# An unused 128-byte tensor ahead of TensorE's moving operands

## What was changed

A tensor of 32 float32 elements for each partition, which nothing reads or writes, is laid in SBUF between the weights and early tensors and the operands of the main loop. Every tensor declared after it starts 128 bytes further on: the moving operands at 192 modulo 256 in place of 64, and with them the working tensors of the other engines (a_split to a_turned, out_stage, turns, angle, gate). The weights, and the tensors of the first stage, x_nat and x_t among them, stay where they are.

```diff
@@ -116,6 +116,7 @@
             wi2 = sb("wi2", [128, F], F32, early)
             wo2 = sb("wo2", [128, FB, C], F32, early)
             wo1_prod = sb("wo1_prod", [128, QB, C], F32, early)
+        lines_between = sb("lines_between", [128, 32])
         relu_hi = sb("relu_hi", [128, 2, 2, TILE], F32R)
         relu_lo = sb("relu_lo", [128, 2, 2, TILE], F32R)
         a_t = sb("a_t", [128, 2, TILE], F32R)
```

## What the kernel has to compute

```python
def mab(q, kv):
    s = scale * (q @ kv.transpose(0, 2, 1))
    a = np.exp(s - s.max(-1, keepdims=True))
    a /= a.sum(-1, keepdims=True) + 1e-09
    return a @ kv
h = mab(I, x)                                   # I: 32 inducing points
x = mab(x, h)
h1 = x @ w_in
x = (np.maximum(h1, 0) + alpha * np.minimum(h1, 0)) @ w_out
h2 = x @ w_in2
return (h2 * np.cos(h2)) @ w_out2
```

## Baseline

| what | value |
|---|---|
| time, median of 3 runs | 992.98 us (992.49 to 993.11) |
| profiled execution: own time | 991.05 us |
| profiled execution: span | 989.3 us |
| mean granted clock of TensorE | 0.998 |
| TensorE matmul busy | 970.1 us, 98%, 4524 instructions |
| TensorE weight load busy | 771.1 us, 78%, 4524 instructions |
| VectorE / ScalarE / GpSimd busy | 786.0 / 792.8 / 522.1 us |
| TensorE's share of the chain that ended last | 93% |

### Its profile

The page is one execution under the profiler, slowest core; times in us unless marked ns, Lnnn a source line. Parts: engine busy times, 40 slices in busy tenths (PEclk is TensorE's granted clock), DMA queues, the critical chain, the costliest instruction groups (busy, mean ns, idle before and its releaser), DMA issues.

```text
span 989.3 us, 14110 instructions
## 1 busy us (share of the span) xinstructions
PE 970.1 (98%) x4524; PEld 771.1 (78%) x4524; DVE 786.0 (79%) x784; ACT 792.8 (80%) x884; POOL 522.1 (53%) x276
## 2 busy tenths in 40 slices
PE   7989999999999999999999999999999999999996
PEld 5657888888788778788787788788888787788885
DVE  5787887887788788788788788788788788788775
ACT  4378887888888888888888888888878888888885
POOL 0474565455554554465455555554555455455565
PEclk9999999999999999999999999999999999999999
DMA  9300001001001001001001001001001001000000
GB/s 331 101 0 11 11 14 21 11 13 21 11 11 21 11 11 21 11 11 21 11 11 21 11 11 21 11 11 21 9 12 21 9 13 20 8 15 13 3 11 15
DMA packets 73835, 23.24 MB, mean 23 GB/s; under 512 B 58048, under 2 KB 69456, under 8 KB 73552
## 3 DMA queue, kind: packets, MB, share of 16 engines
q1 hardware_dynamic: 73728, 22.87, 9.6%
q10 hardware_dynamic: 80, 0.02, 0.0%
HBM read 10.61 MB, written 6.39 MB: 17 GB/s over the span
## 4 chain that ended last, share of the span: by engine, by line
PE 93%; DVE 2%; ACT 2%; issue 1%; POOL 1%; DMA 1%; SPq 0%; ACTq 0%; DVEq 0%; POOLq 0%
PE y_ps L405 18%; PE y_ps L400 18%; PE y_ps L401 18%; PE u_ps L400 9%; PE u_ps L405 9%; PE u_ps L401 9%; PE t_ps L572 9%; PE u_ps L430 1%; DMA x_nat<-in_x 1%; DVE relu_lo L917 1%; PE y_ps L476 1%; PE y_ps L592 1%; PE t_ps L418 1%; PE u_ps L418 0%; ACT turns L701 0%
## 5 line engine op out<-in xcount | busy, mean ns | idle before, releaser
L1055 POOL TENSOR_TENSOR gate_lo<-gate,gate_hi 128x1024 fp32r<-128x1024 f32 (+1 forms) x199 | 468.4, 2354 | 416.9 <-ACT gate_hi L721 416.9
L701 ACT ACTIVATE turns<-u_ps 128x1024 int32<-128x1024 f32 (+1 forms) x198 | 200.1, 1010 | 150.1 <-PE u_ps L405 149.9
L898 DVE SCALAR_TENSOR_TENSOR angle<-turns,u_ps 128x1024 f32<-128x1024 int32 (+1 forms) x198 | 236.7, 1196 | 94.8 <-ACT turns L701 91.6
L943 DVE SCALAR_TENSOR_TENSOR gate<-u_ps,angle 128x1024 f32<-128x1024 f32 (+1 forms) x197 | 237.9, 1208 | 73.6 <-ACT angle L695 71.3
L917 DVE SCALAR_TENSOR_TENSOR relu_lo<-t_ps,relu_hi 128x1024 fp32r<-128x1024 f32 (+1 forms) x195 | 231.9, 1189 | 2.7 <-ACT relu_hi L707 2.7
L695 ACT ACTIVATE angle<-angle 128x1024 f32<-128x1024 f32 (+1 forms) x200 | 207.6, 1038 | 0.9 <-DVE angle L898 0.7
L721 ACT ACTIVATE gate_hi<-gate 128x1024 fp32r<-128x1024 f32 (+1 forms) x199 | 206.8, 1039 | 1.2 <-DVE gate L943 1.1
L707 ACT ACTIVATE relu_hi<-t_ps 128x1024 fp32r<-128x1024 f32 (+1 forms) x195 | 194.6, 998 | 3.0 <-PE t_ps L572 3.0
L400 PE MATMUL y_ps<-relu_hi,wo_hi 128*128 128x512 f32 (+1 forms) x402 | 157.0, 392 | 0.0
L400 PE MATMUL y_ps<-gate_hi,wo_hi 128*128 128x512 f32 (+1 forms) x398 | 155.8, 392 | 0.8 <-DVE out_stage L888 0.8
L400 PE MATMUL u_ps<-y_hi,wi_hi 128*128 128x512 f32 (+1 forms) x396 | 155.2, 392 | 1.1 <-DVE gate L943 1.0
(11 more groups left out here) (143 smaller groups left out, 763.8 us busy)
## 6 DMA issues: line engine op xcount, KB each, us to landing
out<-out_stage SPq DMA_DIRECT2D x96, 64.0 KB, 2.2
x_nat<-in_x SPq DMA_DIRECT2D x11, 512.0 KB, 9.7
a_t<-a_turned SPq DMA_DIRECT2D x352, 16.0 KB, 1.8
wi<-in_moe_w_in SPq DMA_DIRECT2D x2, 1024.0 KB, 14.5
x_nat<-in_x SPq DMA_DIRECT2D x2, 256.0 KB, 3.0
a_t<-a_turned SPq DMA_DIRECT2D x12, 8.0 KB, 1.7
x_nat<-in_x SPq DMA_DIRECT2D x1, 96.0 KB, 10.7
out<-out_stage SPq DMA_DIRECT2D x4, 24.0 KB, 1.9
```

Source lines behind the costliest of these rows:

```text
L701: act.activation(turns[:, c.ring, :, 0:c.width()], u_banks(c), ACT.Identity, bias=0.25).then_inc(turns_set, 1)
L898: dve.scalar_tensor_tensor(out=angle[:, c.ring, :, 0:wide], in0=turns[:, c.ring, :, 0:wide], scalar=0.25, in1=u_banks(c), op0=ALU.subtract ...
L943: dve.scalar_tensor_tensor(out=gate_of(e), in0=u_banks(e), scalar=TWO_PI, in1=angle[:, e.ring, :, 0:e.width()], op0=ALU.mult, op1=ALU.mult ...
L1055: pool.tensor_tensor(lo[:, 0:n], gate_of(g)[:, 0:n], hi[:, 0:n], ALU.subtract).then_inc(gate_lo_set, 1)
```

## A guess before measuring

The prediction took TensorE to bound the kernel where the change acts, and access time as the change's only way to act. Its likeliest term was zero: 992.98 plus 0, forecast as 992.8 us, with a range of 966 to 998 us.

## Measured

The kernel now needs 1.3% less time.

The changed kernel takes 979.38 us (978.75 to 980.51), the kernel before 992.74 us in the same comparison: a ratio of 0.9868, 95% interval 0.9856 to 0.9881, so 13.4 us faster. The profiled execution took 978.75 us with a span of 977.0 us, against 991.05 and 989.3 us before.

The account below looks back on a forecast made before the run.

Parts of the forecast that it names:

- TensorE bounds the main loop: Middle of the run: TensorE busy for all of each 400 us, VectorE, ScalarE and GpSimd for 325, 332 and 216 us.
- 20 ns of each 233.5 ns pitch are not columns: Wide products of the main loop: 512 columns take 213.3 ns at 2.4 GHz, the other 20 ns are something else.
- each nanosecond of pitch is worth 3.9 us: Main loop: 24 full tiles of 161 wide products are 3864, all on the path that sets the end.
- the accesses of the other engines matter little: VectorE, ScalarE and GpSimd beside TensorE: they have a fifth of slack, so changed access times there matter little.
- the likeliest change of the pitch is zero: Wide products: lengths and 64-byte alignment stay, so 992.98 plus 0, about 992.8 us; within 0.2% had chance 0.52.
- the faster side: Whole kernel: faster by over 0.2%, given chance 0.30; the range reached down to 966 us.
- the shift between moving operands and weights: Wide products: strongest way to a faster time, 128 bytes of shift taking away half of the 20 ns, saving 39 us.
- half of the 20 ns and 954 us: Size given to the faster case: half of the 20 ns gone from 3864 products saves 39 us, giving 954 us.
- they all shared one offset: Moving operands in the trace rows: one common offset, so the trace cannot show whether the 20 ns depend on it.

## Review

### Why the gain came, and what the prediction had right and wrong

The main cause of the 13.4 us is the distance, modulo 256 bytes, between where a matmul's moving operand starts in SBUF and where the weights start (moving minus weights): the change took it from 192 to 64, and the pitch of the 512-column products that bound this kernel, the time from one's start to the next one's, fell from 233.3 to 229.0 ns. Four layouts, with byte offsets modulo 256, show that it takes both addresses:

| weights at | moving at | distance | pitch | time |
|---|---|---|---|---|
| 128 (before) | 64 | 192 | 233.3 ns | 992.7 us |
| 0 | 192 | 192 | 233.3 ns | 992.6 us |
| 128 (changed) | 192 | 64 | 229.0 ns | 979.4 us |
| 0 | 64 | 64 | 229.0 ns | 978.2 us |

With the weights shifted as well, the moving operands at 192 brought nothing; with the weights shifted alone and the moving operands left at 64, the whole gain was there. With distance 0 the pitch was 227.0 ns and the time 972.65 us. How the distance acts inside TensorE is not shown: halving the weight load of 6 products in 20 left the time at 991.46 us against 992.32 us, and with four distances in one kernel (985.64 us) the pitch followed neither a product's own weight nor its successor's.

The prediction said that TensorE bounds the main loop; that was right. It said that 20 ns of each 233.5 ns pitch are not columns, counting a column for each cycle of 2.4 GHz. The runs bear out part of it: with the same columns the pitch went to 229.0 ns, and to 227.0 at distance 0, so at least 6.3 ns were not columns. No run shows a pitch of 213.3 ns, so what the rest is stays open.

It said that each nanosecond of pitch is worth 3.9 us, from 3864 products. That holds as a bound: 4.3 ns would be 16.7 us, the main loop got 14.5 us shorter, and the time fell by 13.4 us. One or two distances in a tile are longer than the pitch, and the change lengthened them in sum (a tile in the middle of the run got 0.63 us shorter, where 161 x 4.3 ns are 0.69); ahead of the loop the profiled execution lost 2.4 us, in part to 3.4 us at half clock.

It said that the accesses of the other engines matter little, since they have slack. The runs agree: with their working tensors alone shifted by 128 bytes the kernel took 993.03 us.

It said that the likeliest change of the pitch is zero, because lengths and the 64-byte alignment stay as they are, and so forecast 992.8 us (992.98 plus 0, which is 993.0). This is the step that failed: the term measured 4.3 ns of each pitch. Alignment is a matter of one address, and a matmul with its weight load has two; the relation between them changed from 192 to 64. The measured 979.38 us lies inside the stated range of 966 to 998 us all the same, because the range was kept wide on the faster side, where the prediction put a chance of 0.30. It named the shift between moving operands and weights as the way there, and that is what acted. But it had no row that showed such an effect, and its size was a guess: half of the 20 ns and 954 us, where 4.3 ns and 979.4 us came. That all products showed one pitch was no sign that addresses do not matter, as the prediction itself saw for the moving operands: they all shared one offset, and so did all weights.

### What to carry to other kernels

Where wide matmuls follow each other with no wait, look at the addresses of weights and moving operands together, not at the alignment of either. Padding of 64 or 128 bytes between the two areas costs no instruction; try the distances 0, 64, 128 and 192 and read the number of products begun in a fixed stretch (in 400 us 1713 at distance 192, 1743 at 64, 1755 at 0). Distance 0 was the best of the three measured here; another kernel has to be measured anew. A placement that is good for one stage holds only as long as nothing declared ahead of either area changes size.

### What the hardware showed that was not expected

The pitch of TensorE's wide products depends on the addresses of moving operands and weights together: 233.3 ns at distance 192, 229.0 at 64, 227.0 at 0, for products of 512 columns at full granted clock. Distance 128 was not run by itself. A further 256 bytes for one kind of moving operand and 512 for another changed nothing (233.31 ns). Products of 192 columns kept 0.11 us at distances 192, 64 and 0.

The Trainium skill, in "SBUF — State Buffer", section "Who interferes with whom", gives TensorE two SBUF read ports, one for the moving operand and one for weight loads, and calls them independent. The four layouts above do not bear that out for the time: the same instructions on as many bytes took 992.7 or 979.4 us by the relation of the two addresses, and the measurement decides. At which point the two meet is not shown.

The mean pitch of wide products did not change at all (233.33 ns) where 6 of 20 weight loads read half as much and took 135 ns in place of 188, while single pitches shifted by up to 5 ns down and 3 ns up. The sum over a pair seems to be held by something else than each product's own load; what it is stays open. The narrow products of the same kernel did gain: behind a halved product the median distance went from 112 to 90 ns. Narrow and wide products thus have different limits, and only that of the wide ones went by the distance between the addresses.
